# Another VectorE order and fewer filler matmuls in the attention stage of a linear-attention and mixture-of-experts kernel

## The edit

VectorE's program of a pair gets another order: `mask(0, p + 1)` stands behind `states(p)` and the product of pair p, instead of at the head of pair p + 1; `mask(1, p)` stands behind the decayed queries or the prefix scan, instead of ahead of them. Some router steps change place. The count of fillers falls: at the start from 52 to 24, in the pairs from 6 or more in each to 3 or 6 in six pairs and none in the other ten, and between the stages and ahead of the wide layer too. ScalarE takes the second half of the first expert's weights one place later.

```diff
-            keep_warm(52, Y0, fresh=True)
+            keep_warm(24, Y0, fresh=True)
...
-            fill = {0: 8, 7: 12, 8: 10}
+            fill = {0: 6, 7: 3, 8: 3, 9: 3, 12: 3, 13: 3}
...
-                        keep_warm(fill.get(p, 6), Y0)
+                        keep_warm(fill.get(p, 0), Y0)
...
-  (11, 2): [lambda: logits(1, 1), lambda: keep_warm(8, KV, fresh=True)],
+  (11, 2): [lambda: logits(1, 1), lambda: keep_warm(3, KV, fresh=True)],
-  (15, 3): [lambda: keep_warm(12, KV, fresh=True), lambda: logits(2, 1)]}
+  (15, 3): [lambda: keep_warm(4, KV, fresh=True), lambda: logits(2, 1)]}
...
-            keep_warm(24, KV, fresh=True)
             turn_tile(whole(0))
             rows_in_turn(last, 0, 0)
-            keep_warm(10, KV, fresh=True)
+            keep_warm(5, KV, fresh=True)
...
-                        keep_warm(3 * j, T0, fresh=True)
+                        keep_warm(2 * j, T0, fresh=True)
...
-            keep_warm(8, T0, fresh=True)
+            keep_warm(5, T0, fresh=True)
...
             def first_high():
                 act.wait_ge(kr_r, NR)
-                for hf in range(2):
-                    w1_high(whole(0), hf)
+                w1_high(whole(0), 0)
...
+            steps[15, 3].append(lambda: w1_high(whole(0), 1))
...
                     v_.wait_ge(rPW_moved[n % 2], moved_by(n - 2))
+                    v_.wait_ge(Y_full, pair_of(n - 2) + 1)
...
-            steps = {(7, 0): [lambda: take(0), lambda: softplus_1(0)], (7, 4): [lambda: softplus_2(0)], (7, 1): [lambda: softplus_3(0)],
+            steps = {(7, 4): [lambda: take(0), lambda: softplus_1(0)], (7, 1): [lambda: softplus_2(0)], (7, 2): [lambda: softplus_3(0)],
...
-                if p > 0:
-                    mask(0, p)
                 if j < 2:
                     decayed_k(n + 1 + j)
-                if j == 3:
+                elif j == 3:
                     sum_betas(p // HP)
+                    decayed_r(n + 3)
                 step(p, 0)
...
                 step(p, 4)
-                mask(1, p)
                 if j < 2:
                     decayed_r(n + 1 + j)
                 elif j == 2:
-                    range_all(v_, p // HP)
                     prefix_scan(n + 3)
                 else:
-                    decayed_r(n + 3)
+                    prefix_scan(n + 4)
                 step(p, 1)
+                mask(1, p)
+                if j == 2:
+                    range_all(v_, p // HP)
                 states(p)
-                step(p, 2)
                 if j < 2:
                     products(n + 1 + j)
                 elif j == 2:
                     decayed_k(n + 3)
                 else:
-                    prefix_scan(n + 4)
                     products(n + 3)
+                step(p, 2)
+                if p + 1 < NP:
+                    mask(0, p + 1)
                 step(p, 3)
```

More of the change, by code:

```diff
@@ L766, in _ @@
                      (9, 2): [turns(1, 0, 0)], (10, 0): [turns(1, 0, 1)], (10, 1): [turns(1, 0, 2)],
-                     (10, 2): [lambda: logits(1, 0), turns(1, 1, 0)], (11, 0): [turns(1, 1, 1)], (11, 1): [turns(1, 1, 2)], (11, 2): [lambda: logits(1, 1), lambda: keep_warm(8, KV, fresh=True)],
+                     (10, 2): [lambda: logits(1, 0), turns(1, 1, 0)], (11, 0): [turns(1, 1, 1)], (11, 1): [turns(1, 1, 2)], (11, 2): [lambda: logits(1, 1), lambda: keep_warm(3, KV, fresh=True)],
                      (13, 1): [lambda: ranks(1, lg_taken, 2)],
                      (14, 0): [turns(2, 0, 0)], (14, 1): [turns(2, 0, 1)], (14, 2): [turns(2, 0, 2)],
-                     (15, 0): [lambda: logits(2, 0), turns(2, 1, 0)], (15, 1): [turns(2, 1, 1)], (15, 2): [turns(2, 1, 2)], (15, 3): [lambda: keep_warm(12, KV, fresh=True), lambda: logits(2, 1)]}
+                     (15, 0): [lambda: logits(2, 0), turns(2, 1, 0)], (15, 1): [turns(2, 1, 1)], (15, 2): [turns(2, 1, 2)], (15, 3): [lambda: keep_warm(4, KV, fresh=True), lambda: logits(2, 1)]}
             def step(p, place_):
@@ L1698, in _ @@
             take, softplus_1, softplus_2, softplus_3, choose_1, choose_2, weights, placed, slots = router(v_)
-            steps = {(7, 0): [lambda: take(0), lambda: softplus_1(0)], (7, 4): [lambda: softplus_2(0)], (7, 1): [lambda: softplus_3(0)],
-                     (7, 3): [lambda: choose_1(0)], (8, 4): [lambda: choose_2(0)], (9, 0): [lambda: placed(0), lambda: slots(0)], (9, 1): [lambda: weights(0)],
-                     (11, 3): [lambda: take(1), lambda: softplus_1(1)], (12, 4): [lambda: softplus_2(1)], (12, 1): [lambda: softplus_3(1)],
-                     (12, 3): [lambda: choose_1(1)], (13, 4): [lambda: choose_2(1)], (13, 3): [lambda: placed(1), lambda: slots(1)], (14, 0): [early_1],
+            steps = {(7, 4): [lambda: take(0), lambda: softplus_1(0)], (7, 1): [lambda: softplus_2(0)], (7, 2): [lambda: softplus_3(0)],
+                     (7, 3): [lambda: choose_1(0)], (8, 4): [lambda: choose_2(0)], (9, 4): [lambda: placed(0), lambda: slots(0)], (9, 2): [lambda: weights(0)],
+                     (12, 4): [lambda: take(1), lambda: softplus_1(1)], (12, 1): [lambda: softplus_2(1)], (12, 2): [lambda: softplus_3(1)],
+                     (12, 3): [lambda: choose_1(1)], (13, 0): [lambda: choose_2(1)], (13, 3): [lambda: placed(1), lambda: slots(1)], (14, 0): [early_1],
                      (14, 1): [early_2], (14, 3): [lambda: weights(1)],
```

## The computation

```python
for t in range(S):                      # the attention stage
    cur = einsum('bhd,bhe->bhde', u * k[t], v[t])
    y[:, :, t] = einsum('bhd,bhde->bhe', r[t], state + cur)
    state = w[t][..., None] * state + einsum('bhd,bhe->bhde', k[t], v[t])
logits = x @ w_gate                     # the router, 3072 rows of 384
noisy = logits + log1p(exp(x @ w_noise)) * noise
...                                     # softmax over the best two of 8 experts
out[rows] += weight * (relu(x[rows] @ w1[e]) @ w2[e])     # F = 1024
h = x @ w_in                            # the wide layer, 2048
return (h - tanh(h)) @ w_out
```

## The kernel as it stood

| what | value |
|---|---|
| median of 3 runs | 1108.29 us (1106.8 to 1110.31) |
| profiled execution, its own time | 1107.22 us |
| its span | 1105.7 us |
| TensorE matmuls busy | 1089.0 us, 98% |
| VectorE busy | 679.5 us, 61% |
| ScalarE busy | 576.7 us, 52% |
| GpSimd busy | 176.7 us, 16% |
| mean granted clock of TensorE | 0.992 |

### Profiler output for the unedited kernel

One profiled execution on the slowest core, in us unless ns is written; L12 is line 12 of the kernel. 1 busy time (PEld: TensorE's weight loads), 2 busy tenths in 40 slices (PEclk: granted clock), 3 DMA queues, 4 the chain that ended last, 5 costly groups with the idle time before them and its releaser, 6 DMA issues.

```text
span 1105.7 us, 23410 instructions
## 1 busy us (share of the span) xinstructions
PE 1089.0 (98%) x8473; PEld 985.0 (89%) x8473; DVE 679.5 (61%) x880; ACT 576.7 (52%) x897; POOL 176.7 (16%) x228
## 2 busy tenths in 40 slices
PE   8998989999999999999999999999999999999998
PEld 8887879999999999999999999888888888888887
DVE  7978784799677777777777777433343423434332
ACT  5866645664576666777667776322323233232322
POOL 1322815368200000000000001401102020020000
PEclk9998989999999999999999999999999999999999
DMA  6754716799798888898898886400102020020000
GB/s 195 184 149 116 219 46 216 249 315 316 233 302 292 290 290 289 287 288 291 288 294 288 288 290 218 122 1 23 64 1 85 0 77 8 0 85 0 29 1 29
DMA packets 113395, 186.84 MB, mean 169 GB/s; under 512 B 11952, under 2 KB 72112, under 8 KB 113328
## 3 DMA queue, kind: packets, MB, share of 16 engines
q1 hardware_dynamic: 99136, 155.06, 44.3%
q0 software_dynamic: 6144, 18.88, 5.2%
q10 hardware_dynamic: 8048, 12.00, 2.9%
HBM read 155.78 MB, written 27.33 MB: 166 GB/s over the span
## 4 chain that ended last, share of the span: by engine, by line
PE 89%; DVE 8%; issue 1%; ACT 0%; DMA 0%; SPq 0%; DVEq 0%; ACTq 0%
PE ps L881 6%; PE ps L877 6%; PE ps L878 6%; PE ps L958 6%; PE ps L959 6%; PE ps L957 6%; PE ps L977 6%; PE ps L976 6%; PE ps L975 6%; PE ps L837 4%; PE ps L828 4%; PE ps L829 4%; PE ps L605 4%; PE ps L853 2%; PE ps L854 2%; DVE w_lo L1686 2%
## 5 line engine op out<-in xcount | busy, mean ns | idle before, releaser
L1686 DVE TENSOR_TENSOR w_lo<-w_raw,w_hi 128x1536 fp32r<-128x1536 f32 x140 | 243.3, 1755 | 61.3 <-ACT w_hi L1026 61.2
L1026 ACT ACTIVATE w_hi<-w_raw 128x1536 fp32r<-128x1536 f32 x140 | 204.8, 1484 | 45.8 <-PE ps L881 45.8
L1686 DVE TENSOR_TENSOR gg<-ps,th 128x1024 f32<-128x1024 f32 x48 | 58.8, 1225 | 169.7 <-ACT th L1294 169.7
L2071 POOL DMA_INDIRECT yy<-yg,slot_g x48 | 48.7, 1015 | 645.7 <-DVE w_lo L1686 401.2
L877 PE MATMUL ps<-w_hi,h_hi 128*128 128x384 f32 x440 | 151.7, 345 | 0.1
L881 PE MATMUL ps<-w_hi,h_lo 128*128 128x384 f32 x440 | 148.6, 338 | 0.1
L878 PE MATMUL ps<-w_lo,h_hi 128*128 128x384 f32 x440 | 147.0, 334 | 0.0
L1294 ACT ACTIVATE th<-ps 128x1024 f32<-128x1024 f32 x48 | 49.3, 1027 | 163.0 <-PE ps L959 163.0
L828 PE MATMUL ps<-xT_hi,w_hi 128*128 128x256 f32 x480 | 118.7, 283 | 0.0
L829 PE MATMUL ps<-xT_lo,w_hi 128*128 128x256 f32 x480 | 118.4, 283 | 0.0
L957 PE MATMUL ps<-x2T_hi,win_hi 128*128 128x512 f32 x288 | 112.1, 389 | 0.0
(11 more groups left out here) (274 smaller groups left out, 1990.8 us busy)
## 6 DMA issues: line engine op xcount, KB each, us to landing
w_raw<-in_moe_w SPq DMA_DIRECT2D x140, 768.0 KB, 5.9
xt_in<-xg SPq DMA_DIRECT2D x20, 384.0 KB, 5.9
yg<-y_out ACTq DMA_DIRECT2D x20, 384.0 KB, 5.5
klin<-in_k_rows SPq DMA_DIRECT2D x12, 384.0 KB, 4.5
v_nat<-in_v_pairs SPq DMA_DIRECT2D x16, 288.0 KB, 3.5
wz<-in_w_rows SPq DMA_DIRECT2D x22, 193.8 KB
rlin<-in_r_rows SPq DMA_DIRECT2D x10, 384.0 KB, 5.5
out<-o_out SPq DMA_DIRECT2D x5, 768.0 KB, 4.0
```

Of the source, the lines that this page charges most:

```text
L1026: nc.scalar.activation(dst, src, ACT.Copy).then_inc(s, 1)
L1686: vec.tensor_tensor(dst, a, b, ALU.subtract).then_inc(s, 1)
```

## Measured

New time over old: 0.9961, so close to no change.

The kernel after takes 1103.29 us (median of 19 runs, 1100.52 to 1108.18); the kernel before took 1107.4 us over 19 runs. The ratio is 0.9961 (95% interval 0.995 to 0.9972): 4.1 us faster, a quarter of the 16.5 us forecast, and 0.3 us above the range given. The profiled execution has a span of 1102.6 us, 3.1 us under the one of before.

The account below looks back on a forecast made before the run. The prediction took TensorE and VectorE to bound the attention stage together, through a chain of waits including fillers. Its terms, 3 + 8 + 5 + 0.5, about 16.5 us, led from 1108.3 to 1092 us, range 1081 to 1103.

Parts of the forecast that it names:

- The start: At the start VectorE idles 3.20 us for scores behind 13.60 us of fillers; with 24 of 52, about 3 us come back.
- Inside the pairs: In the attention pairs, two thirds of VectorE's other 12.3 us of waits for scores, about 8 us, return.
- A reading on the way: Inside the pairs, ten pairs lose all fillers and six lose some, about 18 us of TensorE's time in sum.
- The clock: With fewer fillers, TensorE's idle gaps lower its clock; if so in most pairs, about 1120 us; given little weight.
- The handoff: Between the stages, 5.55 us of fillers stand on the chain ahead of the transposes; about 5 us return.
- The fillers ahead of the wide layer: Ahead of the wide layer, the fillers give under 1 us, entered as 0.5 in the sum.

## Looking back

### Why the prediction of 1092 us was wrong: the waits for scores stayed, and the new order met GpSimd's sums

The forecast was faster, 1092 us; the kernel took 1103.29 us, against 1107.4 before. The direction was right, the size was four times too large, and one step of the sum failed outright.

**Main cause.** The change lost 1.2 us inside the pairs of heads, where half of the gain was forecast. VectorE waited there for scores 15.8 us instead of 12.3, and it was busy 135.1 us instead of 130.3 with the same 215 instructions, as the new order runs its long scans behind GpSimd's bonus sums. A scan that starts behind such a sum takes up to 1.0 us more; one took 2.61 us instead of 1.77, where 0.99 us of it overlapped the sum. With the bonus sums cut to one column of 96, the kernel after took 1092.38 us, 10.9 us less, and the kernel before 1104.8 us, 2.5 us less. So the change is worth 12.4 us where GpSimd is out of the way, and 4.1 us as it stands: the sums take 8.3 us of it by the medians. In the profiled executions they take 5.7 us, 3.0 between the masks and 2.1 in the handoff, where the sums stand ahead of GpSimd's scatters; the profiled execution with thin sums was the slowest of its four, 2.9 us above their median.

The sums aren't all of the miss. With them out of the way the change shortened the interval between the first and the last mask by 1.8 us, of the 8 forecast, and VectorE's waits for scores there were still 17.5 us with the change and 15.7 without it. So about 3.0 of the 9.2 us missing inside the pairs are the sums', and about 6 are there without them. That the kernel with thin sums comes to the 1092 us of the forecast is chance.

**The start, forecast at 3 us: right.** VectorE's first mask, which waited for scores behind 13.60 us of fillers, starts 3.6 us earlier.

**Inside the pairs, forecast at 8 us: the step that failed.** The step was that VectorE's 12.3 us of waits for scores there would shrink by two thirds, as the fillers left the chain and the order filled the waits. The interval from the first mask to the last became 156.9 us instead of 155.7, and the waits were 15.8 us. The forecast took the waits for free time that the cut fillers would give back. The runs showed them change their place instead. With the old order and the fillers cut, VectorE's waits for scores fell to 8.1 us, but TensorE's waits for masks ahead of the scores rose from 6.4 to 12.1 us and the interval was 155.2 us against 155.7. With the new order, TensorE waits 1.0 us there, but inside `intra`, the product of the masked scores and the values, it waits 13.9 us for masks instead of 2.6: in pairs 2 and 3 of a batch the second mask stands behind two scans, and TensorE waits up to 3.65 us for it. The order by itself gave no gain: with all fillers back the kernel took 1123.13 us, and with the pairs' fillers alone put back the interval was 158.0 us, with VectorE busy 136.7 us, the stretched scans included. The forecast priced neither the sums nor the waits of TensorE. It named no gain from the router steps, either, whose move ended 5.3 us of VectorE's waits for the router's logits.

A reading on the way was wrong as well: the 87 fillers cut from the pairs are about 22 us of TensorE's time at 0.255 us each, and not 18. No term of the sum rested on it.

**The clock, named as the way to the other side: half right.** It was given little weight, as the new order was to make the gaps shorter. It made waits of 2.35 and 3.65 us instead, and the mean granted clock between the masks fell from 0.95 to 0.83. Where the scores ran at the low level VectorE waited 1.39 to 1.70 us for them, and 0.3 to 0.6 us in most of the other pairs. The time did not come near the 1120 us named for this case. How many of the missing microseconds are the clock's was not isolated: fillers sized to the waits hardly raised it (0.85), and with the pairs' fillers back it was 0.95 but the waits for scores were 16.6 us and the interval 158.0. In the Trainium skill, "TensorE: Matmul & The Clock Gate", section "What's actually happening", the clock is described as held down by default and released by activity; the trace agrees in that the same 24 matmuls took 1.52 us behind a wait of 3.65 us and 0.91 us behind one of 0.85 us, and, behind one of 2.35 us, still 0.91.

**The handoff, forecast at 5 us: mis-sized.** Taking 5.55 us of fillers out moved the transposes of the first rows 1.6 us closer to the last mask. Those rows pass through GpSimd's scatters and a load that was issued at 185.28 us in the kernel before and took about 3 us, and so they arrived just as the fillers ended. ScalarE's wait of 5.5 us for the transposes was read as a wait for the fillers; it was as much one for the rows. With these 24 fillers alone put back, in a profile with the clock at 0.50 just before, the transposes began at 188.34 us instead of 184.29 and the kernel took 1106.48 us, so in some runs the fillers do end last. Behind the transposes 1.0 us was lost again. The clock was 0.75 from 184 to 196 us, after TensorE had stood still for 6.4 us; with the 24 fillers put back it was 1.00 there, which left 917.9 us to the end instead of 918.3, so that the clock is not shown to be the whole of it.

**The fillers ahead of the wide layer, forecast at under 1 us:** not measured apart.

### What to carry to other kernels

A filler on the chain of waits may show only that its engine had nothing better to do. What its removal is worth is the gap to the next thing that would have released the following work, here the rows' load issued at 185.28 us, and where two engines wait for each other in turn it may be nothing: the wait moves to the other engine. Before instructions change places, look at what a third engine does at the new place: a scan of VectorE with both inputs in SBUF that starts behind a GpSimd sum pays for the overlap, a mask that reads PSUM doesn't. And a mask that another engine waits for costs that engine up to 3.65 us of waiting when it is put behind two long scans.

### What the runs showed of the hardware that was not expected

A GpSimd sum of 1.4 us costs a VectorE scan that starts behind it nearly all of their overlap (0.84 of 0.99 us, 0.33 of 0.47), inside the scan's recorded time, so that it looks like a slow scan and not like a wait. Where the scan started first it kept its 1.76 us, and the sum took 2.60 us instead of 1.40. The same 16 sums were worth 10.9 us in the changed kernel and 2.5 us in the kernel before.

The mean granted clock of a single kernel differs between its runs, and its time with it: 1102.1 us at 0.981 and 1118.2 us at 0.962 in the kernel with sized fillers, 1105.09 us at 0.997 and about 1109.5 us at 0.989 in the kernel before. All the changed kernels with full work spread more than the kernel before with its 1105.1 to 1110.3 us, the one with all fillers and the new order too (1115.1 to 1124.0 us at 0.987 to 0.978), so that the number of fillers alone does not set the spread.
